# State products first in the attention of a chunk, key transposes behind the first expert, and side work at other steps of a fused attention and two-expert kernel

### What does this kernel compute?

```python
# B, H, S, D = 4, 8, 768, 48; model 384; ff1 1024; ff2 2048
for t in range(S):
    cur = einsum('bhd,bhe->bhde', u * k[t], v[t])
    y[t] = einsum('bhd,bhde->bhe', r[t], state + cur)
    state = w[t][:, :, :, None] * state + einsum('bhd,bhe->bhde', k[t], v[t])
x = y as (B * S, H * D)
h = x @ w_in1
e = exp(h - max(h)); sm = e / (sum(e) + 1e-9); solu = h * sm
ln = (solu - mean) / sqrt(var + 1e-6) * g_ln
x2 = ln @ w_out1
h2 = x2 @ w_in2
out = maximum(0.01 * h2, h2) @ w_out2
```

### Which lines change?

- Attention of a chunk (`attend`): the products of the queries with the carried state are made for all pairs first, and the products of the masked scores with the tokens follow, each pair waiting for its mask only then.
- Key transposes: they move from behind the scores (s = 3) to behind `expert_in` of the chunk before (s = 8), into the bank `TB` instead of `KT`, and ScalarE takes them at s = 1 instead of s = 4. Chunk 3 keeps the old places. The scores wait for this copy, since they use the same bank.
- Layer norm: moments at s = 1 instead of 2, the row scale on GpSimd at s = 2 instead of 3. The normalisation stays at s = 3.
- GpSimd's product of the next chunk's queries with the decay moves from s = 3 to s = 5.
- The decay scan of chunk 4, its first reciprocal and one low part of W1 are done ahead of the opening stage.
- The low parts of the weights in the opening stage follow a table, and those of W2 come later, the last two at its last step. TensorE waits for them one by one.

```diff
--- before.py
+++ after.py
@@ -53,6 +53,8 @@
 LEAD = 28
 
 
+LOW_PARTS = {1: ((3, 1),), 2: ((3, 2), (2, 4)), 5: ((3, 3),), 6: ((3, 4), (1, 0)), 7: ((2, 5), (2, 6)), 10: ((3, 5),),
+             11: ((3, 6), (1, 1)), 12: ((2, 7), (3, 7)), 15: ((1, 2), (1, 3))}
 HH, LH, HL = (0, 0), (1, 0), (0, 1)
 
 
@@ -313,7 +315,7 @@
             return MISC[:, (a // 2 + 1) * 512:(a // 2 + 2) * 512]
 
         def keys_of(b, m):
-            return TB if first(b, m) else KT
+            return KT if first(b, m - 1) and not first(b, m) else TB
 
         def portions(b, m):
 
@@ -329,7 +331,7 @@
 
         def due(b, m, s, part):
 
-            own, after = {8: ("max", "he")}, {1: ("stats",), 2: ("moments",), 3: ("scale", "rows")}
+            own, after = {8: ("max", "he")}, {1: ("stats", "moments"), 2: ("scale",), 3: ("rows",)}
             out = []
             if exists(b, m) and part in own.get(s, ()):
                 out.append(m)
@@ -533,10 +535,10 @@
                         decayed_state(b, m)
                     if s == 2 and not ahead:
                         own_token(b, m, 0)
-                    if s == 3 and exists(b, m + 1):
-                        decayed_queries(b, m + 1)
                     if s == 5:
                         own_token(b, m, 1)
+                    if s == 5 and exists(b, m + 1):
+                        decayed_queries(b, m + 1)
                     if s == 8 and exists(b, m + 1):
                         end_keys(b, m + 1)
 
@@ -656,7 +658,7 @@
 
             def item(b, m, s):
                 if exists(b, m):
-                    if s == 4:
+                    if s == (4 if first(b, m - 1) else 1):
                         take_keys(b, m)
                     if s == 6 and exists(b, m + 1):
                         part_heads(b, m + 1)
@@ -943,9 +945,10 @@
 
             def prepare(b, m, s, attend=True):
                 if attend and exists(b, m) and exists(b, m + 1):
-                    if s == 2:
+                    ahead = first(b, m - 1)
+                    if s == 2 and not ahead:
                         decay(b, m + 1)
-                    if s in (3, 4, 5, 6):
+                    if s in (3, 4, 5, 6) and not (ahead and s == 3):
                         inverse(b, m + 1, s - 3)
                     if s == 7:
                         undecayed_keys(b, m + 1)
@@ -1004,14 +1007,8 @@
                         item_mid(b, m, s)
                         item_end(b, m, s)
                     if opening(b, kind, so):
-                        if f == 0:
-                            low_part(0, 3)
-                        if f % 2 == 0 and 4 + f // 2 < GROUPS[2]:
-                            low_part(2, 4 + f // 2)
-                        if f % 2 == 1 and 1 + f // 2 < GROUPS[3]:
-                            low_part(3, 1 + f // 2)
-                        if f % 2 == 0 and 0 < f // 2 <= GROUPS[1]:
-                            low_part(1, f // 2 - 1)
+                        for w, g in LOW_PARTS.get(f, ()):
+                            low_part(w, g)
 
             nc.vector.memset(floor[:, :], FLOOR).then_inc(judged, 1)
             nc.vector.memset(FLOOR_PS, FLOOR).then_inc(judged, 1)
@@ -1078,6 +1075,9 @@
             undecayed_keys(0, 3)
             low_part(0, 2)
             low_part(3, 0)
+            low_part(0, 3)
+            decay(0, 4)
+            inverse(0, 4, 0)
             take_x2(0, 0)
             for b in range(B - 1):
                 run(b, batch_steps(False, b == 0))
@@ -1171,13 +1171,11 @@
                 if s == 3:
                     wait(pe, dve_he, chunks(b, m, 2))
                     scores(b, m)
-                    transpose_keys(b, m)
+                    if first(b, m - 1):
+                        transpose_keys(b, m)
                 if s == 5:
-                    wait_tok(pe, b, m)
                     wait(pe, act_keT, chunks(b, m, 1, 1))
-                    for a in range(PAIRS):
-                        wait(pe, dve_masked, chunks(b, m, PAIRS, a // 2 * 2 + 2))
-                        attend(b, m, a).then_inc(pe_y, 1)
+                    attend(b, m)
                     if m % CPB < CPB - 1:
                         fresh_state(b, m)
                 if s == 7:
@@ -1185,18 +1183,26 @@
                     transpose_y(b, m)
                 if s == 8:
                     expert_in(b, m)
-
-            def attend(b, m, a):
+                    if exists(b, m + 1):
+                        if m % CPB < CPB - 1:
+                            wait(pe, dve_state, states(b, m))
+                        transpose_keys(b, m + 1)
+
+            def attend(b, m, pairs=range(PAIRS)):
 
                 inter = m % CPB > 0
+                wait_tok(pe, b, m)
                 if inter:
-                    if a == 0:
-                        wait(pe, dve_state, states(b, m - 1))
-                    mm(Y[:, a * PC:(a + 1) * PC], queries(b, m)[:, a, :], state[:, a, :], a == 0, False)
-                for h in range(2):
-                    c = (2 * a + h) * D
-                    last = mm(Y[:, c:c + D], masked(b, m)[:, a, h, :], tokens(2, b, m)[:, c:c + D], not inter and a == 0 and h == 0, True)
-                return last
+                    wait(pe, dve_state, states(b, m - 1))
+                    for a in pairs:
+                        mm(Y[:, a * PC:(a + 1) * PC], queries(b, m)[:, a, :], state[:, a, :], a == 0, False)
+                for a in pairs:
+                    wait(pe, dve_masked, chunks(b, m, PAIRS, a // 2 * 2 + 2))
+                    for h in range(2):
+                        c = (2 * a + h) * D
+                        last = mm(Y[:, c:c + D], masked(b, m)[:, a, h, :], tokens(2, b, m)[:, c:c + D],
+                                  not inter and a == 0 and h == 0, True)
+                    last.then_inc(pe_y, 1)
 
             def fresh_state(b, m):
                 for a in range(PAIRS):
@@ -1206,8 +1212,10 @@
 
             def scores(b, m):
 
-                if m % CPB > 0 and not first(b, m):
+                if first(b, m - 1) and not first(b, m):
                     wait(pe, dve_state, states(b, m - 1))
+                elif not first(b, m):
+                    wait(pe, act_keT, chunks(b, m, 1, 1))
                 for a in range(PAIRS):
                     if first(b, m):
                         ready = m * PAIRS + sum(n for at, n in portions(0, m) if at <= a)
@@ -1230,12 +1238,6 @@
                 else:
                     pe.wait_ge(dve_state, m)
                 transpose_keys(0, m)
-
-            def first_attend(m, pairs):
-                wait_tok(pe, 0, m)
-                for a in pairs:
-                    pe.wait_ge(dve_masked, m * PAIRS + a // 2 * 2 + 2)
-                    attend(0, m, a).then_inc(pe_y, 1)
 
             def first_state(m):
                 pe.wait_ge(act_keT, m + 1)
@@ -1323,8 +1325,8 @@
                 wait(pe, dve_lo, marks(b, fp))
                 if opening(b, kind, so) and f % 2 == 0:
                     pe.wait_ge(split_lo[3], f // 2 + 1)
-                if isinstance(b, int) and b == 0 and kind == "M1" and so == 1 and f == 0:
-                    pe.wait_ge(split_lo[1], GROUPS[1])
+                if isinstance(b, int) and b == 0 and kind == "M1" and so == 1 and f % 2 == 0:
+                    pe.wait_ge(split_lo[1], f // 2 + 1)
                 for m in range(KM):
                     if f == 0:
                         if kind == "M2":
@@ -1360,21 +1362,21 @@
 
             pe.wait_ge(consts, 6)
             first_scores(0)
-            first_attend(0, (0, 1))
+            attend(0, 0, (0, 1))
             first_keys(0)
-            first_attend(0, (2, 3))
+            attend(0, 0, (2, 3))
             first_state(0)
             first_transposes(0)
             first_expert(0, (0,))
             first_scores(1)
             first_keys(1)
-            first_attend(1, range(PAIRS))
+            attend(0, 1)
             first_state(1)
             first_scores(2)
             first_expert(0, (1,))
             first_transposes(1)
             first_keys(2)
-            first_attend(2, range(PAIRS))
+            attend(0, 2)
             first_state(2)
             first_expert(1)
             first_transposes(2)
```

### What did one profiled run look like?

The page is one execution under the profiler, slowest core; times in us unless marked ns, Lnnn a source line. Parts: engine busy times, 40 slices in busy tenths (PEclk is TensorE's granted clock), DMA queues, the critical chain, the costliest instruction groups (busy, mean ns, idle before and its releaser), DMA issues.

```text
span 821.3 us, 12133 instructions
## 1 busy us (share of the span) xinstructions
PE 786.5 (96%) x4624; PEld 738.1 (90%) x4624; DVE 515.9 (63%) x1026; ACT 342.2 (42%) x676; POOL 172.9 (21%) x202
## 2 busy tenths in 40 slices
PE   3999978989999999999999999999999999999996
PEld 2768878979999999998999999999999989999996
DVE  7887977656656666476566667666765666453332
ACT  3575444343343443444434434334433343334332
POOL 6424223131212112112212221122122122000000
PEclk9999989999999999999999999999999999999999
DMA  8950220230220310203202202203112030000000
GB/s 233 310 187 1 59 58 1 58 87 1 58 58 2 87 34 25 59 3 85 58 1 58 56 33 59 57 2 87 32 27 59 1 88 30 1 0 30 2 1 33
DMA packets 18849, 43.52 MB, mean 53 GB/s; under 512 B 2272, under 2 KB 14688, under 8 KB 18400
## 3 DMA queue, kind: packets, MB, share of 16 engines
q1 hardware_dynamic: 15136, 34.81, 17.0%
q10 hardware_dynamic: 3648, 7.87, 2.8%
HBM read 37.95 MB, written 4.72 MB: 52 GB/s over the span
## 4 chain that ended last, share of the span: by engine, by line
PE 78%; ACT 1%; DVE 0%; issue 0%; POOL 0%; ACTq 0%; POOLq 0%
PE BANKS L1133 54%; PE MISC L1133 20%; PE BANKS L1308 2%; PE MISC L1157 1%; PE MISC L1150 1%; ACT LN L624 0%; DVE RL L962 0%; DVE Rraw L955 0%; ACT RH L689 0%; ACT Rraw L685 0%; DVE X2L L979 0%; POOL rstd L520 0%; ACT X2H L706 0%; ACT OUT L712 0%; POOL nbias L522 0%
## 5 line engine op out<-in xcount | busy, mean ns | idle before, releaser
L685 ACT ACTIVATE Rraw<-BANKS 128x384 f32<-128x384 f32 x128 | 62.9, 492 | 237.2 <-PE BANKS L1133 237.0
L955 DVE TENSOR_TENSOR Rraw<-BANKS,Rraw 128x384 f32<-128x384 f32 x128 | 71.1, 556 | 137.9 <-ACT Rraw L685 137.8
L1133 PE MATMUL BANKS<-RH,W4H 128*128 128x384 f32 x384 | 135.0, 351 | 0.9 <-DVE RL L962 0.8
L1133 PE MATMUL BANKS<-X2H,W3H 128*128 128x384 f32 x384 | 130.4, 340 | 0.2 <-DVE X2L L979 0.2
L1133 PE MATMUL BANKS<-RH,W4L 128*128 128x384 f32 x384 | 130.4, 339 | 0.0
L1133 PE MATMUL BANKS<-RL,W4H 128*128 128x384 f32 x384 | 130.0, 339 | 0.0
L1133 PE MATMUL BANKS<-X2L,W3H 128*128 128x384 f32 x384 | 129.4, 337 | 0.0
L1133 PE MATMUL BANKS<-X2H,W3L 128*128 128x384 f32 x384 | 129.2, 337 | 0.0
L689 ACT ACTIVATE RH<-Rraw 128x384 fp32r<-128x384 f32 x128 | 67.2, 525 | 83.3 <-DVE Rraw L955 83.3
L824 DVE RECIPROCAL ki<-att 112x128 f32<-112x128 f32 x96 | 89.1, 937 | 0.3 <-issue 0.3
L962 DVE TENSOR_TENSOR RL<-Rraw,RH 128x384 fp32r<-128x384 f32 x128 | 67.9, 531 | 22.5 <-ACT RH L689 22.5
(11 more groups left out here) (137 smaller groups left out, 1503.2 us busy)
## 6 DMA issues: line engine op xcount, KB each, us to landing
att<-rkw SPq DMA_DIRECT2D x48, 288.0 KB, 4.9
out<-OUT SPq DMA_DIRECT2D x8, 576.0 KB, 6.3
rtok<-r_tok SPq DMA_DIRECT2D x22, 192.0 KB, 4.9
ktok<-k_tok SPq DMA_DIRECT2D x22, 192.0 KB, 4.9
vtok<-v_tok SPq DMA_DIRECT2D x22, 192.0 KB, 4.9
W3raw<-w_in ACTq DMA_DIRECT2D x1, 3072.0 KB, 14.3
W4raw<-w_out ACTq DMA_DIRECT2D x1, 3072.0 KB, 17.9
W1raw<-w_in SPq DMA_DIRECT2D x1, 1536.0 KB, 10.7
```

The costliest lines, as they stand in the source:

```text
L685: nc.scalar.activation(Rraw[:, fp % 2, :], PR[fp % 2][:, 0:ST], ACT.Copy, scale=0.01).then_inc(act_slope, 1)
L955: nc.vector.tensor_tensor(Rraw[:, fp % 2, :], PR[fp % 2][:, 0:ST], Rraw[:, fp % 2, :], ALU.max).then_inc(dve_relu, 1)
L1133: return nc.tensor.matmul(dst, lhsT, rhs, start=start, stop=stop, skip_group_check=True)
```

### How fast was the old version?

| what | value |
|---|---|
| time, median of 3 runs | 829.51 us |
| profiled execution: its own time, its span | 823.23 us, 821.3 us |
| TensorE busy (matmul) | 786.5 us, 96% of the span |
| VectorE, ScalarE, GpSimd busy | 515.9, 342.2, 172.9 us |
| TensorE busy from 80 to 100, 100 to 120, 120 to 140 us | 17.06, 16.19, 17.00 of 20 us each |
| TensorE busy from 180 to 290 us | 110.00 of 110 us |
| TensorE busy from 400 to 640 us | 240.00 of 240 us |
| a later chunk (294.62 us): from the start of the two state products of a pair to its token products | first pair 0.19 us, the other three 0.26 us |
| a later chunk (321.74 us): four key transposes, start to the next matmul | 0.32 us |
| the fp32r matmul behind them, start to the next | 0.26 us (the ones after it 0.17 us) |

### Faster or slower?

Change in run time: -2.4%.

| kernel | median | runs | span of the profiled execution |
|---|---|---|---|
| before | 829.47 us | 5 (824.09 to 829.66) | 821.3 us |
| changed | 809.09 us | 5 (804.45 to 809.55) | 802.5 us |

The ratio is 0.976, with a 95% interval of 0.9734 to 0.9787: 20.4 us faster between the medians, 18.8 us between the two profiled executions. The measured time lies 0.4 us under the low end of the forecast range, which is less than the interval is wide (807.4 to 811.8 us by the ratio).

What follows compares the result with a forecast made beforehand. The prediction took TensorE to bound the kernel and summed 8 (gaps) + 1 (output sum) + 5.5 (clock) + 0.5 (later chunks) = 15 us, hence 814.5 us, about 1.8% faster, between 809.5 and 820.5 us.

Steps and rivals of the forecast that it cites:

- The step that TensorE is starved in the opening stage and nearly all of the gain comes from there: Whole kernel: TensorE has almost no gap from 180 us on, so nearly all the gain must come from the opening stage.
- The step that the key copy, the normalisation and the mask form one late chain, of whose 8.5 us of gaps 8 go, and 1 of the 1.4 us for the output sum: Opening stage: of 8.5 us of TensorE's key and normalisation gaps about 8 go, and 1 of 1.4 us for VectorE's sum.
- The step that the mask ends just before TensorE arrives: Opening stage: earlier moments and scale, and two weight parts cleared from VectorE's queue, let the mask end just before TensorE arrives.
- The step that 6.9 us are lost to the clock and 5.5 come back: After the opening stage's gaps: lower granted clock loses 3.4 + 1.7 + 1.8 = 6.9 us; without the gaps 5.5 us return.
- The step that the later chunks give 0.5 us: Some 20 later chunks: grouped state products save, lone transposes cost a slow switch; between 2 us and nothing, counted 0.5 us.
- The strongest way to end slower, that GpSimd's end keys come late for the moved transposes: Every chunk: TensorE waits about a microsecond before the moved transposes and drops its clock, for 832 us; chance of slower 0.03.

### Why the forecast had the direction and most of the size right, and where it missed

**The main cause.** In the opening stage VectorE's queue ended too late in the masks. Relieving that queue alone (low parts of the weights at other steps; one low part of W1 and, for chunk 4, the decay scan and the first reciprocal taken ahead of the stage) made the kernel 13 us faster, 816.06 against 829.1 us, and shortened the stretch from the 3rd to the 8th chunk's output transposes from 162.72 to 151.10 us, 11.6 of the 16.5 us that the whole change saves there. Putting back only the old steps of the low parts in the changed kernel cost 11.1 us (820.21 against 809.09 us). The low parts did harm in two ways: they stood ahead of the mask, and they slowed GpSimd's row scale, on which the normalisation and the key copy behind it wait (2.01 us under VectorE's low parts at the two longest gaps, 0.55 us with the relieved queue). That is read from the traces; no run separates the two.

Early moments and an early row scale, with the query product moved, brought the stretch from 151.10 to 146.02 us once the queue was relieved (810.74 us). The early moments and row scale alone brought nothing (829.73 us). How much of the 5.1 us belongs to the query product was not run. The moved key transposes and the grouped state products brought nothing in this stretch (146.02 and 146.23 us); the key move gave 3 us behind it.

**The step that TensorE is starved in the opening stage and nearly all of the gain comes from there.** Right in the main. Of the 18.8 us between the profiled executions, 16.5 came from that stretch, 2.9 from the 16 chunks behind it and 0.2 from the end, less 0.8 us of a later start. The medians lie 20.4 us apart; no trace shows where the other 1.6 us are.

**The step that the key copy, the normalisation and the mask form one late chain, of whose 8.5 us of gaps 8 go, and 1 of the 1.4 us for the output sum.** The sum of 9 us was met: TensorE's idle time in the stretch fell from 13.9 to 4.8 us, by 9.1 us. Its parts were not. All 8.5 us of those gaps went, but new waits of 1.4 us for a mask and 0.3 us for a low part took their place, the output sum gave all of its 1.4 us, and waits that the forecast left out gave another 0.9 us, so that the sum fits partly by luck. The way of the output sum was another as well: with the query product at its old step and only VectorE's queue relieved, that wait was gone too, since in the kernel before two low parts stood right ahead of the sum (78.90 to 81.21 us). The reading of the wait rows held in the main. The profile put 6.3 us on ScalarE's key copy, since that came last, but with the key move alone these two gaps only became 1.3 and 1.2 us shorter. They stayed, 2.5 and 1.3 us long, ended by the mask, and the opening stretch stayed at 162.76 us. With the early moments alone the waits for the key copy and the normalised rows vanished, and 8.7 us of waits for masks stood in their place; the kernel took 829.73 us. Several results come due at the same point, and a gap goes only when all are early.

**The step that the mask ends just before TensorE arrives.** It did for the 5th and 6th chunk, by 0.12 us; at the 7th TensorE waited 1.4 us for it. What the forecast did not see is that the earlier row scale stands ahead of GpSimd's token products, waits for the moments, and so holds these products back until they run on top of VectorE's decay scan: four scans took 1.36 us before, 2.14 us in the changed kernel and 2.93 us with the early moments alone. So the early row scale is not free, it moves the mask back by 0.8 to 1.6 us, and only a relieved queue pays for that. Whether the products could stay ahead of the scale was not tried. In the timeline of the changed kernel (VectorE, then GpSimd, start and us):

```profile
96.63 2.14 DVE L818 TENSOR_TENSOR_SCAN att<-att,floor 112x128 f32<-112x128 f32 x4
...
100.01 1.22 DVE L839 TENSOR_TENSOR A<-MISC,causal 128x512 f32<-128x512 f32 x2
```

```profile
97.30 1.20 POOL L509 TENSOR_TENSOR rtok<-rtok,ub 128x384 f32<-128x384 f32 x1
98.57 1.53 POOL L511 TENSOR_TENSOR rtok<-rtok,ktok 128x384 f32<-128x384 f32 x1
```

The Trainium skill, page "GPSIMD Engine Reference", section "1. Specifications", says that GpSimd shares its SBUF interfaces with VectorE and that the two contend where an instruction of VectorE has two SBUF inputs. The trace agrees: the scan reads two tensors from SBUF and is slowed; so is the subtraction of the high part, which took 1.30 us under a product of GpSimd at 102.93 us and 0.49 us elsewhere; a reciprocal with one input at 99.14 us, under GpSimd's second token product, took its usual 0.94 us. It goes the other way too: GpSimd's row scale took 0.55 us, but 1.20 or 2.01 us when a low part, a subtraction with two SBUF inputs, came on VectorE right behind the moments or shortly after.

**The step that 6.9 us are lost to the clock and 5.5 come back.** All came back, so this term was 1.5 us too small. The granted clock was 0.83 from 100 to 120 us and 0.91 from 140 to 160 and from 160 to 180 us; it is 1.00 in all of these in the changed kernel, which makes 20 x (0.17 + 0.09 + 0.09) = 7.0 us. Idle time and clock together are 9.1 + 7.0 = 16.1 us, against 16.5 measured. With the relieved queue alone the same count gives 7.7 us of idle time and 3.6 us of clock, 11.3 us against 11.6 measured. The Trainium skill, page "TensorE: Matmul & The Clock Gate", section "Part 1: The HAM clock gate (the "warmup" mystery)", names two levels, 1.2 and 2.4 GHz. The traces agree: in the kernel before, the granted clock was 0.50 from 109 to 113 us, behind the gap of 3.8 us, and 1.00 from 115 us on; the fp32r matmuls of 384 columns followed each other every 0.32 us just behind 113 us and every 0.17 us later.

**The step that the later chunks give 0.5 us.** The largest miss, 2.4 us of the 5.4 us by which the forecast was too high: it was 2.9 us. The forecast priced the grouped state products at up to 0.2 us saved a chunk and the transposes standing alone at 0.09 us lost, and both prices are wrong. Grouping is worth nothing: the part from the 8th to the 24th chunk took 513.75 us with the key move alone and 513.83 us with the grouping as well. The state products became 1.76 us shorter there, and the token products behind them 1.72 us longer (starts to the next start, summed). The key move is worth 3 us there. All four executions with the moved transposes took 513.75 to 514.09 us for this part, all four with the old place 516.22 to 516.76 us.

Summing TensorE's starts to the next start by kind in that part shows what it is not. Scores, key transposes and the first matmul behind each, with the first one behind the first expert, take 39.7 us before and 39.6 us after: leaving the scores costs 0.36 us for the first matmul instead of 0.26, but the scores themselves take 1.54 us instead of 1.73. Most of the difference sits in the ordinary fp32r matmuls: 1776 of them take 313.4 us before and 311.4 us after, and 311.3 us with the key move alone. Some 0.6 us of these 2.0 us are in a few long steps of 0.25 to 0.34 us, 20 before and 15 after; the others differ slightly in every step. What is left of the 2.9 us, 0.8 us, is spread over the attention products and the transposes of the normalised rows. Why ordinary matmuls follow each other slightly faster when another small group went before them stays open.

**The strongest way to end slower, that GpSimd's end keys come late for the moved transposes.** It did not happen: no wait of TensorE for GpSimd is in the trace of the changed kernel.

### What carries over to other kernels?

When several results come due at one point, the wait row names only the last; move that one, and the next takes its place. Before moving work earlier, list for each engine when every input of the starved step is ready, and count the gain up to the second latest only: here 1.3 us of a gap of 3.8 us. A step that is moved ahead on an engine that works in order holds back the work that it overtakes, for as long as it waits itself; check where that work then falls, and what it shares with the engine that is being waited for. A wait for a small instruction can be the work of a third engine: here GpSimd's scale of one column took 2.01 instead of 0.55 us under VectorE's subtractions.

### What did the runs show of the hardware?

- GpSimd's elementwise products slowed VectorE's scan from 1.36 to 2.93 us for four of 112x128, and a subtraction of 128x384 from 0.49 to 1.30 us; a reciprocal with one input was not slowed (0.94 us).
- The other way, VectorE's subtractions of 128x768 slowed GpSimd's row scale of 128x1 from 0.55 to 1.20 us when they started right behind the moments, and to 2.01 us when a reciprocal stood between.
- Small idle gaps didn't always cost clock. With only VectorE's queue relieved, the clock stayed at 1.00 behind a gap of 1.25 us, and behind one of 1.36 us it fell to 0.50 from 162 to 168 us, the lower of two levels. In the changed kernel it stayed at 1.00 behind a longer gap of 1.45 us. TensorE did small attention products behind all three, so neither the length of the gap nor these products alone decide it; what does stays open.
- fp32r matmuls of 128x384 followed each other every 176.5 ns on average with one order of the small groups and every 175.3 ns with the other (313.42 and 311.41 us over 1776, a few long steps included). The 16 chunks took 516.22 to 516.76 us in four executions with the one order and 513.75 to 514.09 us in four with the other.
- Between executions of the same changed kernel the start, up to the 3rd chunk's output transposes, took 43.9 or 47.7 us, which is 3.8 of the 4.4 us between spans of 802.5 and 806.9 us.
